# Attention, token routing and two expert layers on one core: digit-wise router search counted on TensorE

**Profile.** How to read it: one execution, slowest core, us unless ns; L and a number is a source line. 1 busy time by engine, 2 the same in 40 slices (tenths; PEclk the granted TensorE clock), 3 DMA queues, 4 the chain that set the end, 5 groups by cost and what they waited for, 6 DMA issues and landing times.

```text
span 1211.9 us, 22788 instructions
## 1 busy us (share of the span) xinstructions
PE 1073.6 (89%) x7073; PEld 950.2 (78%) x7073; DVE 908.9 (75%) x2658; ACT 464.1 (38%) x1137; POOL 434.2 (36%) x420
## 2 busy tenths in 40 slices
PE   5999999301799999999999999999999999999997
PEld 4777777301788888889888988888898889889886
DVE  5777666588688588768876886788588768868874
ACT  4767666101233433333333334332433333343333
POOL 2777000002322552344244325522542343255224
PEclk9999999755799999999999999999999999999999
DMA  5787554102201130122022111301220221113011
GB/s 124 200 213 209 130 125 109 29 0 69 80 18 36 44 113 0 55 67 69 0 78 79 35 35 43 105 9 35 70 87 0 78 79 35 35 43 109 4 44 60
DMA packets 135656, 83.53 MB, mean 69 GB/s; under 512 B 83920, under 2 KB 118736, under 8 KB 135568
## 3 DMA queue, kind: packets, MB, share of 16 engines
q1 hardware_dynamic: 128928, 60.86, 18.5%
q0 software_dynamic: 6640, 21.76, 5.9%
HBM read 70.02 MB, written 12.58 MB: 68 GB/s over the span
## 4 chain that ended last, share of the span: by engine, by line
PE 55%; DVE 18%; issue 6%; ACT 1%; DVEq 0%; POOLq 0%; POOL 0%; ACTq 0%
PE b_bank L1154 18%; PE b_bank L1156 17%; PE b_bank L1155 17%; DVE at_least L1014 4%; DVE onehot L1058 3%; DVE threshold L1013 2%; DVE counts L1016 2%; PE b_bank L1139 2%; PE b_bank L1149 1%; DVE small L999 1%; DVE key L1010 1%; DVE g L1108 1%; DVE key L1007 1%; DVE passed_i L1001 1%; DVE small L1000 1%
## 5 line engine op out<-in xcount | busy, mean ns | idle before, releaser
L876 POOL TENSOR_TENSOR hT_lo<-g,hT_hi 128x384 fp32r<-128x384 f32 x128 | 131.3, 1026 | 378.2 <-ACT hT_hi L931 378.0
L1154 PE MATMUL b_bank<-yT_hi,wi_hi 128*128 128x384 f32 x512 | 179.6, 351 | 0.0
L1156 PE MATMUL b_bank<-yT_hi,wi_lo 128*128 128x384 f32 x512 | 172.2, 336 | 0.0
L1155 PE MATMUL b_bank<-yT_lo,wi_hi 128*128 128x384 f32 x512 | 171.8, 335 | 0.0
L1154 PE MATMUL b_bank<-wo_hi,hT_hi 128*128 128x512 f32 x384 | 153.8, 400 | 0.0
L1156 PE MATMUL b_bank<-wo_hi,hT_lo 128*128 128x512 f32 x384 | 151.4, 394 | 0.0
L1155 PE MATMUL b_bank<-wo_lo,hT_hi 128*128 128x512 f32 x384 | 150.8, 393 | 0.0
L931 ACT ACTIVATE hT_hi<-g 128x384 fp32r<-128x384 f32 x128 | 67.3, 526 | 203.1 <-DVE g L1108 203.1
L1108 DVE SCALAR_TENSOR_TENSOR g<-neg,minus_slope,g 128x384 f32<-128x384 f32 x128 | 79.9, 624 | 68.5 <-ACT neg L928 68.0
L1014 DVE TENSOR_TENSOR at_least<-chosen_value,threshold 128x576 bf16<-128x576 f32 x146 | 115.2, 789 | 6.6 <-DVE threshold L1013 1.8
L927 ACT ACTIVATE g<-b_bank 128x384 f32<-128x384 f32 x128 | 62.2, 486 | 142.1 <-PE b_bank L1156 136.7
(11 more groups left out here) (163 smaller groups left out, 2419.0 us busy)
## 6 DMA issues: line engine op xcount, KB each, us to landing
w_stage<-in_moe_w_dram SPq DMA_DIRECT2D x134, 256.0 KB, 2.8
arena<-in_q_dram SPq DMA_DIRECT2D x24, 256.0 KB, 3.0
arena<-in_k_dram SPq DMA_DIRECT2D x24, 256.0 KB, 3.1
arena<-in_v_dram SPq DMA_DIRECT2D x24, 256.0 KB, 3.7
x_rows<-arena SPq DMA_DIRECT2D x24, 256.0 KB, 2.6
stage<-in_moe_w_in_dram POOLq DMA_DIRECT2D x16, 256.0 KB, 4.3
stage<-in_moe_w_out_dram POOLq DMA_DIRECT2D x16, 256.0 KB, 3.5
arena<-in_v_dram SPq DMA_DIRECT2D x16, 32.0 KB, 2.4
```

What stands on the lines that cost most here:

```text
L876: pool.tensor_tensor(hT[1][:, s % 3, :], g32[:, s % 2, :], hT[0][:, s % 3, :].bitcast(F32), ALU.subtract).then_inc(t_gr, 1)
L1154: pe.matmul(dst, stat[0], mov[0], start=first, stop=False)
L1155: pe.matmul(dst, stat[0], mov[1], start=False, stop=False)
L1156: return pe.matmul(dst, stat[1], mov[0], start=False, stop=last_)
```

**Starting point.**

| | before |
|---|---|
| median of 3 runs | 1210.52 us |
| lowest and highest | 1208.27 and 1215.03 us |
| the profiled execution's own time | 1213.71 us |
| its span in the profile | 1211.9 us |
| TensorE matmul busy | 1073.6 us (89%) x7073 |
| VectorE busy | 908.9 us (75%) x2658 |
| ScalarE busy | 464.1 us (38%) x1137 |
| GpSimd busy | 434.2 us (36%) x420 |
| mean granted TensorE clock | 0.953 |

**Computes.**

```python
# attention: B=4, H=8, S=768, D=64, ALiBi bias, 8 global keys and a local window of 96
a = softmax(scale * q @ k.T + bias, masked) @ v        # per batch and head
x = a.transpose(0, 2, 1, 3).reshape(3072, 512)

# first layer: N=3072 tokens, E=8 experts, cap = N // E = 384 tokens each
logits = x @ w_gate
order = argsort(-logits.flatten())
for idx in order:                                      # greedy: best value first
    tok, e = idx // E, idx % E
    if assigned[tok] >= 0 or counts[e] >= cap: continue
    assigned[tok] = e; counts[e] += 1
for e in range(E):
    out[assigned == e] = relu(x[assigned == e] @ w1[e]) @ w2[e]      # 512 -> 1024 -> 512

# second layer, the same for all tokens: 512 -> 2048 -> 512
h = out @ w_in
result = (max(h, 0) + alpha * min(h, 0)) @ w_out
```

**Change tried.** The search takes one digit of several bits in a step: 2 bits first, then six digits of 5 bits for the first expert (`DIGIT`) and five of 6 bits for the later ones (`LOOP_DIGIT`). VectorE compares each token's best value with 31 or 63 thresholds (`at_least`; 32 or 64 in the last step). TensorE counts, by 24 accumulating matmuls for each step, one for each block of tokens, with the comparisons as the stationary operand and a table of each token's best experts (`isbest`, 8 columns) as the moving one. VectorE marks the thresholds that an expert fills (`flagged`), and a second matmul adds up the marks. The one-hot rows are 128 columns wide; which of the three parts of the list a token belongs to is held in the moving operand (`whose`, 6 columns). A trip now holds the whole search for the next expert, in slots written out by hand (`READY` for VectorE, `SUMMED` for TensorE). Ahead of the loop the three transposes of the first gathered rows go to three banks, and the first split of w1 stands before the gather. In attention, ScalarE and VectorE copy the transposed probabilities of a pair earlier among their other work. The load of the gate weights has a semaphore of its own and is issued after the first loads of q, k and v.

```diff
-                sp.dma_start(wg[:], w_gate.rearrange("(c p) e -> p c e", p=P)).then_inc(s_par, 16)
...
                 load_q(0)
                 load_k(0)
                 load_v(0)
+                sp.dma_start(wg[:], w_gate.rearrange("(c p) e -> p c e", p=P)).then_inc(s_wg, 16)
...
-                            for h in range(3):
-                                probabilities(g, h)
+                            probabilities(g, 0)
                         if 1 <= g <= TT:
                             copy_pair(g - 1, 0)
                         if g < TT:
-                            probabilities(g, 3)
+                            probabilities(g, 1)
                         if g + 1 < TT:
                             queries(g + 1)
+                        if g < TT:
+                            probabilities(g, 2)
+                            probabilities(g, 3)
...
-                dve.wait_ge(s_par, 48)
+                dve.wait_ge(s_par, 32)
...
-                            for h in range(6):
+                            for h in range(5):
                                 biased(g, h)
                         if 1 <= g <= TT:
                             copy_pair(g - 1, 1)
                         if 1 <= g < TT:
-                            for h in range(6, H):
+                            for h in range(5, H):
...
-            TS = 4
-            STEPS = 16
-            OG = 6
-            NG = TT // OG
...
+            OG = 12
+            DIGIT, DIGITS = 5, 6
+            JN = 2 ** DIGIT
+            LOOP_DIGIT, LOOP_DIGITS = 6, 5
+            LOOP_JN = 2 ** LOOP_DIGIT
...
+            passes = onehot[:].rearrange("p a (b j) -> p (a b) j", b=TT // OG)
...
+            FIRST_X = [psX, psY[0], psY[1]]
...
+            FINAL = 2 * LOOP_DIGITS + 2
+            RI = FINAL + 3
+            READY = [("h", 0), ("h", 2), ("h", 3), ("h", 4), ("h", 5), ("h", 6), ("h", 7), ("a", 7), ("h", 10), ("h", 11), ("h", 12), ("h", 13),
+                     ("h", 14), ("h", 15), ("h", 17), ("h", 18)]
+            SUMMED = [("h", 2), ("a", 0), ("h", 4), ("a", 2), ("h", 6), ("a", 4), ("a", 6), ("h", 8), ("h", 11), ("a", 9), ("h", 13), ("a", 11),
+                      ("h", 15), ("h", 17), ("h", 18)]
...
+                def positions(l, sums_at):
+
+                    l(dve.tensor_copy(sm[:, 0, 0:4], sums_at))
+                    l(dve.tensor_tensor(sm[:, 1, 0:1], sm[:, 0, 1:2], sm[:, 0, 2:3], ALU.add))
+                    dve.scalar_tensor_tensor(pg, sg, sm[:, 0, 0:1], gt_, ALU.add, ALU.subtract)
+                    l(dve.scalar_tensor_tensor(pq, se, sm[:, 1, 0:1], eq_, ALU.add, ALU.subtract))
+                    dve.tensor_tensor(pg, pg, gt_, ALU.mult)
+                    dve.tensor_tensor(pq, pq, eq_, ALU.mult)
+                    l(dve.tensor_scalar(cs, geq, -1000.0, 1000.0, ALU.mult, ALU.add))
+                    l(dve.tensor_tensor(pg, pg, pq, ALU.add))
+                    l(dve.tensor_tensor(pos, pg, cs, ALU.add))
+
+                    l(dve.tensor_tensor(past[:], pos.rearrange("p (a t) -> p a t", a=1).broadcast_to((P, CT + 1, TT)),
+                                        edges[:].rearrange("p (c a) -> p c a", a=1).broadcast_to((P, CT + 1, TT)), ALU.is_ge))
+                    l(dve.scalar_tensor_tensor(low, past[:, 1, :], -float(P), pos, ALU.mult, ALU.add))
+                    l(dve.scalar_tensor_tensor(low, past[:, 2, :], -float(P), low, ALU.mult, ALU.add))
+                    l(dve.tensor_tensor(past[:, 0:CT, :], past[:, 0:CT, :], past[:, 1:CT + 1, :], ALU.subtract))
+                    for w in range(2):
+                        last = dve.tensor_tensor(whose[:, :, :, w], past[:, 0:CT, :].rearrange("p c t -> p t c"),
+                                                 who[:, :, w:w + 1].broadcast_to((P, TT, CT)), ALU.mult)
+                    return last
+
+                def list_part(a, z):
+
+                    for t in range(a, z):
+                        last = dve.tensor_scalar(onehot[:, t % OG, :], iota_c[:], low[:, t:t + 1], None, ALU.is_equal)
+                    return last
...
+                def at_least(a, z, j0, j1):
+                    return dve.tensor_tensor(passes[:, a:z, 0:j1 - j0], best[:, a:z].rearrange("p (t a) -> p t a", a=1).broadcast_to((P, z - a, j1 - j0)),
+                                             thrJ[:, j0:j1].bitcast(F32).rearrange("p (a j) -> p a j", a=1).broadcast_to((P, z - a, j1 - j0)), ALU.is_ge)
+
+                def flagged(J, counts):
+                    return dve.tensor_scalar(flags[0:J, :], counts, float(CAP), None, ALU.is_ge)
...
+                def chosen(l, found, before_expert=None):
+
+                    l(dve.tensor_scalar(sm[:, 1, :], found, sm[:, 0, 0:1], None, ALU.is_equal))
+                    l(dve.scalar_tensor_tensor(sm[:, 2, :], sm[:, 1, :], -100.0, iota_far[:], ALU.mult, ALU.add))
...
+                def first_expert():
+
+                    def l(ins):
+                        link(ins, lambda n: n)
+
+                    half = TT // 2
+                    best_values(l)
+                    for d in range(DIGITS + 1):
+                        a, z = (0, 3) if d == 0 else (1, JN) if d < DIGITS else (0, JN)
+                        shift = DIGIT * (DIGITS - d)
+                        if d > 0:
+                            l(dve.tensor_scalar(thrJ[:, a:z], stepsJ[:, a:z], shift, key[:, 0:1], ALU.logical_shift_left, ALU.bitwise_xor))
+                        at_least(0, half, a, z).then_inc(t_fge, 1)
+                        at_least(half, TT, a, z).then_inc(t_fge, 1)
+                        dve.wait_ge(t_fct, d + 1)
+                        flagged(z - a, bank[0][0:z - a, 0:NE]).then_inc(t_ffl, 1)
+                        dve.wait_ge(t_fn, d + 1)
+                        l(dve.tensor_reduce(sm[:, 0, 0:1], bank[1][:, 0:NE], AX.X, ALU.max))
+                        if d == 0:
+                            first_key(l)
+                        elif d < DIGITS:
+                            l(dve.tensor_copy(passed_i[:], sm[:, 0, 0:1]))
+                            l(dve.tensor_scalar(key[:], passed_i[:], shift, key[:, 0:1], ALU.logical_shift_left, ALU.bitwise_xor))
+                    chosen(l, bank[1][:, 0:NE]).then_inc(t_fin, 1)
+                    dve.wait_ge(t_fout, 1)
+                    positions(l, psR[:, 32:36])
+                    for g in range(4):
+                        if g >= 2:
+                            dve.wait_ge(t_fout, g)
+                        list_part(g * TT // 4, (g + 1) * TT // 4).then_inc(t_fin, 1)
+                    dve.wait_ge(t_fout, 5)
+                    listed(l, psR[:, 64:64 + 2 * CT])
...
+                    d = k // 2
+                    shift = LOOP_DIGIT * (LOOP_DIGITS - d)
                     if k == 0:
-
-                        l(dve.tensor_reduce(best[:], L[:, :, :], AX.X, ALU.max))
-                        l(dve.tensor_tensor(tke, Lt, over_e(best[:]), ALU.is_equal))
-                        l(dve.tensor_scalar(tk[:], tk[:], DEAD, -DEAD, ALU.mult, ALU.add))
-                        dve.tensor_tensor(Cv, tke, Lt, ALU.add)
-
-                        dve.memset(thr[:, 0:1], -0x40000001)
-                        dve.memset(thr[:, 1:2], 0)
-                        l(dve.memset(thr[:, 2:3], 0x40000000))
-                    elif k <= STEPS:
-
-                        l(dve.tensor_reduce(sm[:, 0, 0:TS - 1], psR[:, 0:(TS - 1) * NE].rearrange("p (j e) -> p j e", e=NE), AX.X, ALU.max))
-                        l(dve.tensor_scalar(sm[:, 1, 0:TS - 1], sm[:, 0, 0:TS - 1], float(CAP), 0.0, ALU.is_ge, ALU.add, accum_out=sm[:, 2, 0:1]))
-                        l(dve.tensor_copy(passed_i[:], sm[:, 2, 0:1]))
-                        if k == 1:
-
-
-                            l(dve.tensor_scalar(key[:], passed_i[:], 30, -2 ** 31, ALU.logical_shift_left, ALU.bitwise_xor))
-                            l(dve.tensor_scalar(sign[:], key[:], 31, 0x7fffffff, ALU.arith_shift_right, ALU.bitwise_and))
-                            l(dve.tensor_tensor(key[:], key[:], sign[:], ALU.bitwise_xor))
+                        best_values(l)
+                        at_least(0, TT, 0, 3).then_inc(t_in, 1)
+                    elif k < FINAL and k % 2:
+                        flagged(in_digit(d), psR[0:in_digit(d), 0:NE]).then_inc(t_in, 1)
+                    elif k <= FINAL:
+
...
-                        l(dve.tensor_tensor(ge[:].rearrange("p j e t -> p j (e t)"), over_j(C[:].rearrange("p e t -> p (e t)")), over_jt(thr[:].bitcast(F32)), ALU.is_ge))
-                        with nc.allow_low_precision("counts up to TT are exact in bfloat16"):
-                            dve.tensor_reduce(cnt[:].rearrange("p (j e) -> p j e", e=NE), ge[:, :, :, :], AX.X, ALU.add).then_inc(t_in, 1)
...
+                            j0 = LOOP_JN - in_digit(d)
+                            l(dve.tensor_scalar(thrJ[:, j0:], stepsJ[:, j0:], shift, key[:, 0:1], ALU.logical_shift_left, ALU.bitwise_xor))
```

(113 more changed lines are left out.)

162 lines of the change are left out of this document (83 added, 79 removed).

**Outcome.** Change in run time: -4.0%.

| | before | after |
|---|---|---|
| median | 1212.78 us, 4 runs | 1164.04 us, 4 runs |
| lowest and highest | 1208.27 and 1218.51 us | 1163.16 and 1164.35 us |
| ratio after / before | | 0.9595, interval 0.955 to 0.9639 |
| span in the profile | 1211.9 us | 1162.3 us |
| TensorE matmul busy | 1073.6 us x7073 | 1095.6 us x7861 |

The account below looks back on a forecast made before the run. Attention and trips were taken as bound by TensorE, the stage between by unhidden VectorE-TensorE turns. 1210.5 - 41 (ahead of the loop) - 11 (trips) - 7 (attention) - 1 (start) = 1150 us, 1133 to 1172 in 8 of 10 cases.

Parts of the forecast that it names:

- the search ahead of the loop: Search for the first expert: seven steps of 3.0 us in place of 17, 51 us to 20 us, 31 us less.
- its term for the trips: Eight trips of the loop: net 1.3 us less a trip, 11 us less in all.
- its term for attention: Attention: TensorE's 0.45 us wait for ScalarE's copy goes, over some 20 blocks, about 7 us less.
- this stretch: End of attention to first trip: search 31, list 3 and last stretch 7 us less, together 41 us.
- The new step: Search ahead of the loop: comparisons, 12 uncovered matmuls, short VectorE operations and one more matmul, 3.0 us a step.
- The list: Ahead of the loop: list and its chain from 14.4 to 11 us with a third of the one-hot columns, 3 less.
- The gather's stretch: Last stretch ahead of the loop, 17.6 us: loses two search steps and turns at one bank, 7 us less.
- The forecast 1 us for the start: Start of the kernel: gains 1 us.
- the removed counts: In each trip: TensorE loses 17 counts of 0.19 us each.
- the narrow run: In each trip: TensorE gains six runs of 24 narrow matmuls at 0.80 us each.
- The waits: In the trips: most of TensorE's waits for counts, 20.7 us over eight trips, go away.
- The strongest way to the other side: Narrow matmuls accumulating into one place don't overlap, 0.19 us each: about 1345 us; chance of any slower result 0.04.

**Why the prediction was right in its total and where its terms were off.**

The prediction was 1150 us with a range of 1133 to 1172 us; 1164.04 us was measured, 48.7 us less than before where 60 were forecast. Its largest term, the search ahead of the loop, came true; its term for the trips failed in sign, and its term for attention was half of what came.

**The main cause is the search for the first expert, which nothing hides.** From the end of attention to the first trip the kernel took 82.6 us before and 43.3 us after; the prediction had 41 us off this stretch, and 39.3 us came off. Of it the search gave 29.8 us (50.2 to 20.4 us). A run that kept the counting on TensorE and went back to 2 bits a step took 38.6 us for the search and 17.8 us more in all. So the search fell by 11.6 us because TensorE counts (a step of 2.96 us became one of 2.38 us, and sixteen steps are enough where there were seventeen) and by 18.2 us because seven steps do what sixteen did. The new step, which the prediction put together from rows at 3.0 us, was measured as 2.92 us.

**The list gave 2.0 us, the prediction had 3.** It counted on one-hot rows with a third of the columns. Their time did not shrink to a third: with 128 columns a group of six rows follows the one before every 0.97 us ahead of the loop, 0.16 us a row, against 0.25 us with 384 columns. A comparison that works out the three parts took 1.21 us in place of the 0.26 us that it takes in each trip; it started while GpSimd's first split of w1, which the change puts ahead of the gather, was running, and ended 0.1 us after it:

```profile
239.87 1.29 POOL L868 TENSOR_TENSOR w_lo<-w_stage,w_hi 128x512 fp32r<-128x512 f32 x1 [26.23 <-ACT w_hi L916]
...
240.07 1.21 DVE L1015 TENSOR_TENSOR past_edge<-router_rows,edges 128x96 f32<-128x96 f32 x1
```

That a VectorE instruction is held up while GpSimd splits was read from rows, here and in the earlier kernel's trips below, and was not tried by itself. The Trainium skill, SBUF — State Buffer, section SBUF: two separate sides, says that GpSimd and a VectorE instruction that reads two operands in SBUF take a shared pair of ports as an exclusive lock for a whole instruction; these rows agree with it. The gather's stretch lost 7.5 us, where 7 were forecast; how this divides among the two search steps that stood there, the three banks and the earlier split was not tried.

**Attention gave 14.1 us, twice the 7 forecast.** The mechanism was right: with both copy orders put back, the time rose by 14.75 us and TensorE waited 12.0 us for ScalarE's copy again; with VectorE's order alone put back it rose by 4.5 us. The mis-sized term is the price of a block. The prediction took the 0.45 us that the row showed as idle ahead of the second run of transposes, times some 20 blocks, as about 7 us, where the product is 9. The waits for that copy added up to 11.7 us, and even they are too little: the matmuls' ends are modelled, so a wait can be hidden in part, and within the run the second four transposes also wait for VectorE's copy. The distance between the starts of the two runs tells it: 1.98 us before, 1.37 us after, 0.6 us, and a block went from 8.86 to 8.23 us. The forecast 1 us for the start was seen as 1.2 us at the first transpose; but with both copy orders put back attention ended no earlier than before in spite of it, so it is no gain of its own.

**The trips gave nothing and cost 5.0 us, where 11 us of gain were forecast.** This step failed. The prediction took 17 counts at 0.19 us, four list parts and 2.6 us of waits off each trip and put six runs of narrow matmuls at 0.80 us, short sums and two list parts on it: 1.3 us more work for TensorE and 1.3 us less time. At the same clock TensorE's busy time in a trip went from 107.0 us (the two trips of 109.3 us) to 110.8 us, 3.8 us more.

The term most out of size is what the removed counts had cost. The prediction priced each at its own duration, 0.19 us; but a count that TensorE did not wait for lengthened the distance between the full matmuls on either side of it from 0.18 us only to 0.22 us. An estimate from these figures: some 0.7 us a trip for 17 counts in place of 3.2 us. Next comes the narrow run, priced at 0.80 us from a run of 18 with 128 columns: 1.14 us from the full matmul before it to the one behind, 0.96 us more than without it, another 1.0 us a trip. The two estimates, 3.5 us, are more than the 2.5 us by which the work was missed (3.8 - 1.3); how the rest divides was not separated. With the same matmuls given full operands of 128x128 the kernel took 1140.27 us, 23.8 us less than the changed kernel, 3.0 us a trip, so the narrow form alone costs more than the trips' whole growth.

The waits fell, though by less than forecast. TensorE's wait for the counts did vanish, 20.7 us in eight trips, but 7.9 us of waits for GpSimd's half of w1 took its place, 1.1 us in seven of the eight trips. In a short trip of before that half was ready only at 877.73 us, after the wait for the counts was over (877.44 us): one wait had hidden the other. All waits in the loop fell from 25.4 to 9.4 us.

The prediction also had the earlier trips as all alike. Five of the seven measured distances were 112.4 to 112.6 us, and in each of these trips one VectorE instruction took 1.5 us longer (a comparison 2.20 to 2.29 us in place of 0.76 us, or the thresholds 1.69 to 1.78 us in place of 0.23 us) while GpSimd split w1; TensorE stood still for 2.3 to 2.5 us, and then the granted clock was at its lower level, 0.50 (1.2 GHz), for some 3.4 us, which cost 1.6 us (busy 108.7 us in place of 107.1 us). In the two trips with a wait of 0.7 us there the clock stayed at 1.00, and so it did in the new kernel from the second trip on, where the longest wait is 1.1 us. So the change also gave back about 8 us of clock (5 x 1.6), which no term of the prediction held. Together: 30 us of added work (8 x 3.8), less 16 us of waits and 8 us of clock, is 6 us, and 5.0 us were measured.

The strongest way to the other side, matmuls that do not overlap at all at 0.19 us each, did not happen: they follow each other every 33 ns.

The Trainium skill, TensorE: Matmul & The Clock Gate, section Weight-path perf modes — Fast Weight Load (FWL) and DoubleRow, says that the faster load of weights is used when the operand has 128 columns and is not FP32. The load of 63 columns took 115 ns on average in the trips and that of 128 columns of the same type 96 ns, and the pace fell from 33 to 26 ns, which agrees. The Trainium skill, TensorEngine Tiling (Array Packing), section Key Properties, says that a change of the tiling mode drains TensorE; a narrow matmul started 0.27 us behind the start of its predecessor and a full one 0.18 us, which would agree with it if a narrow matmul among full ones is such a change; the runs do not show that it is. Whether the gap comes from the rows or the columns of the operand alone was not separated: the narrow counts have 63 columns, the narrow sums 63 rows, and both show it.

The predicted and the measured terms, in us: start -1 and -1.2; attention -7 and -14.1; ahead of the loop -41 and -39.3; trips -11 and +5.0. That the time lies in the range is in part luck: 7 us too little in attention made up for nearly half of the 16 us too much in the trips.

**What to carry to other kernels.**

A serial search between engines is paid by the number of turns: here seven steps of 2.92 us beat sixteen of 2.38 us, and other widths were not tried. Where small matmuls interrupt a TensorE that is always busy, give them full 128x128 operands even if half of the columns are never read: here that was worth 23.8 us. Count a wait that you remove only up to the next one behind it. Read what a small matmul or a wait costs in a pipelined engine from the distance between the starts on either side, with it and without it: a count that lasted 0.19 us cost 0.04 us, and a wait shown as 0.45 us cost 0.6 us. And look whether all trips of a loop are alike before one of them is taken for the rest.

**What the runs showed of the hardware that was not expected.**

- A bf16 stationary operand of 63 columns took longer to load (115 ns on average) than one of 128 columns (96 ns), and a run of 24 matmuls with 8 moving columns went at 33 against 26 ns each.
- A matmul of another shape than its neighbours (128 rows by 63 columns, or 63 rows by 128 columns, among 128x128) costs a gap: 0.37 us from the full matmul before it to the one behind it, against 0.22 us with 128x128.
- In the kernel before, TensorE's granted clock fell to 0.50 for some 3.4 us in each trip in which it had just stood still for 2.3 to 2.5 us, and stayed at 1.00 in the two trips with a wait of 0.7 us at that place; the trips took 112.4 to 112.6 and 109.3 us.
- In each of these long trips a VectorE instruction on which that wait depends was long while GpSimd split w1: a comparison of 0.76 us took up to 2.29 us, or an operation on 3 elements of each partition took up to 1.78 us in place of 0.23 us. Whether the number of such trips is also what makes the runs of that kernel scatter (1208.27 to 1221.44 us, against 1163.16 to 1164.35 us after) is not shown, as one execution of it was traced.
